# Expert stage of a fused attention, feed-forward and expert kernel: gate copies moved to the sum, the first turn of u behind four products, the split of the next expert in other places, its loads released chunk by chunk

**Trace summary.** The page is one execution under the profiler, slowest core; times in us unless marked ns, Lnnn a source line. Parts: engine busy times, 40 slices in busy tenths (PEclk is TensorE's granted clock), DMA queues, the critical chain, the costliest instruction groups (busy, mean ns, idle before and its releaser), DMA issues. The chain is left out here.

```text
span 497.3 us, 10298 instructions
## 1 busy us (share of the span) xinstructions
PE 457.2 (92%) x3478; PEld 393.9 (79%) x3479; DVE 224.5 (45%) x564; ACT 177.0 (36%) x462; POOL 73.1 (15%) x81
## 2 busy tenths in 40 slices
PE   1899899999999999999999999599999999997993
PEld 1588889988998999899899978377777877675772
DVE  5867834462443344343325736353222222646351
ACT  2776533434333333334213432112221222455340
POOL 0301722220011000000000001011111111110111
PEclk9999999999999999999999999799999999999998
DMA  8997124300301220200127020911111111016200
GB/s 273 331 302 244 58 63 145 124 29 28 112 28 53 63 78 27 101 1 1 39 90 297 22 103 27 358 43 43 42 42 42 42 42 37 4 38 265 112 0 2
DMA packets 20674, 46.70 MB, mean 94 GB/s; under 512 B 3756, under 2 KB 7468, under 8 KB 20640
## 3 DMA queue, kind: packets, MB, share of 16 engines
q1 hardware_dynamic: 18240, 39.99, 23.7%
q0 software_dynamic: 2400, 6.24, 3.8%
HBM read 37.89 MB, written 9.96 MB: 96 GB/s over the span
## 5 line engine op out<-in xcount | busy, mean ns | idle before, releaser
L669 PE MATMUL bank<-x_hi,w_hi 128*128 128x256 f32 x432 | 127.4, 295 | 2.8 <-DVE w_lo L1149 1.9
L669 PE MATMUL bank<-x_hi,w_lo 128*128 128x256 f32 x432 | 122.1, 283 | 0.0
L669 PE MATMUL bank<-x_lo,w_hi 128*128 128x256 f32 x432 | 122.0, 283 | 0.0
L669 PEld LDWEIGHTS bank<-x_hi,w_hi 128*128 128x128 f32 x432 | 82.4, 191 | 7.1 <-DVE w_lo L1149 2.5
L669 PEld LDWEIGHTS bank<-x_lo,w_hi 128*128 128x128 f32 x432 | 82.6, 191 | 0.0
L669 PEld LDWEIGHTS bank<-x_hi,w_lo 128*128 128x128 f32 x432 | 82.4, 191 | 0.0
L1621 POOL TENSOR_TENSOR probs<-probs,rowinv 128x480 f32<-128x480 f32 x24 | 23.7, 988 | 189.9 <-DVE rowinv L1134 189.9
L1664 POOL DMA_INDIRECT rows<-x_rows,index_next x16 | 16.8, 1051 | 188.2 <-DVE index_next L1357 118.6
L1006 ACT ACTIVATE up<-bank 128x512 f32<-128x512 f32 x28 | 16.7, 598 | 77.7 <-PE bank L784 60.6
L970 ACT COPY h_a<-bank 128x256 f32<-128x256 f32 x36 | 13.4, 373 | 85.4 <-PE bank L669 85.4
L794 PE MATMUL pair<-e_hi,u_hi 128*128 x88 | 37.2, 423 | 6.4 <-DVE u_lo L1352 6.4
(11 more groups left out here) (241 smaller groups left out, 805.5 us busy)
## 6 DMA issues: line engine op xcount, KB each, us to landing
e_raw<-experts_dram SPq DMA_DIRECT2D x24, 512.0 KB, 7.1
w_raw<-ffn_w_dram SPq DMA_DIRECT2D x7, 768.0 KB, 13.2
v_w<-v_dram SPq DMA_DIRECT2D x24, 192.0 KB, 3.2
k_all<-k_all_dram SPq DMA_DIRECT2D x8, 400.0 KB, 4.9
q_t<-q_dram SPq DMA_DIRECT2D x24, 128.0 KB, 4.1
x_rows<-y_rows SPq DMA_DIRECT2D x12, 256.0 KB, 2.8
out_dram<-y_rows SPq DMA_DIRECT2D x12, 256.0 KB, 2.9
v_nat<-v_nat_dram SPq DMA_DIRECT2D x3, 512.0 KB, 8.3
```

The source lines that it names most:

```text
L669: mm = pe.matmul(ring_of(gr, n)[:, 0:GT], w_parts[a][:, f, (w * KD + k) * P:(w * KD + k + 1) * P], x_parts[c][:, gr % XS, k, :], start=i = ...
```

**Timings so far.**

| what | value |
| --- | --- |
| median of 3 runs | 499.88 us |
| span of the profiled execution | 497.3 us |
| TensorE busy | 457.2 us (92%) |
| VectorE busy, ScalarE busy | 224.5 us (45%), 177.0 us (36%) |
| TensorE busy share, granted clock in slice 26 of 40 (about 311 to 323 us) | 5 tenths, 7 tenths |
| one split of a chunk: high on ScalarE, low on VectorE | 1051 ns, 1219 ns (window 360 to 480 us) |

**Reference program.**

```python
def _moe2_ref(x, w_skip, w_gate, w1, w2):      # x: 1536 x 512, w1: 8 x 512 x 1024, w2: 8 x 1024 x 512
    do_compute = x @ w_skip > 0
    out = x.copy()
    xc = x[do_compute]
    logits = xc @ w_gate
    e_idx = np.argmax(logits, axis=1)
    probs = softmax(logits)
    gate_w = probs[np.arange(len(xc)), e_idx]
    y = np.zeros_like(xc)
    for e in range(E):
        mask = e_idx == e
        h = np.maximum(xc[mask] @ w1[e], 0.0)
        y[mask] = gate_w[mask, None] * (h @ w2[e])
    out[do_compute] = xc + y
    return out
```

**Change tried.** The copies `now` go from ahead of the low part of u to just ahead of the sum, in all straight blocks and in the loop. The second half of up is cut after 4 matmuls and no longer after 6, with the turn of the first half behind the cut. The flag "halfway" of the table becomes two, `alone` (the expert has one block and another expert follows) and `nears` (the block is the last but one of its expert); `nears` splits now come at the end of that block, and the chunks are shared out anew. The load of a chunk waits for the split of the same chunk of the expert before, and no longer for all eight.

```diff
-        table = place("table", [1, NB, 3], I32, "tables")
+        table = place("table", [1, NB, 4], I32, "tables")
...
+        ALL_UP, UP_FIRST, UP_REST = range(3 * KD), range(4), range(4, 3 * KD)
...
                     e = sp.value_load(expert_list[0:1, bass.ds(a, 1)], min_val=0, max_val=NE - 1)
-                    sp.wait_ge(e_lo_done, ECH * a)
                     sp.wait_ge(expert_left, a)
                     for c in range(ECH):
+                        sp.wait_ge(e_lo_done, ECH * (a - 1) + c + 1)
                         sp.dma_start(part_of(e_raw[c], set_of(a)),
...
-            def up_product(n, na, half, ks):
-                for k in ks:
-                    pe.wait_ge(e_lo_done, ECH * na + k + 1)
-                    for a, c in MM3:
-                        mm = pe.matmul(ps_up[half][:], (r_hi, r_lo)[a][:, k, :],
-                                       part_of(e_parts[c][k], set_of(na), half * 512, 512),
-                                       start=(k == 0 and a + c == 0), stop=(k == KD - 1 and a == 1))
-                if k == KD - 1:
+            def up_product(n, na, half, products):
+                for i in products:
+                    k, (a, c) = i // 3, MM3[i % 3]
+                    if i % 3 == 0:
+                        pe.wait_ge(e_lo_done, ECH * na + k + 1)
+                    mm = pe.matmul(ps_up[half][:], (r_hi, r_lo)[a][:, k, :],
+                                   part_of(e_parts[c][k], set_of(na), half * 512, 512),
+                                   start=i == 0, stop=i == 3 * KD - 1)
+                if products[-1] == 3 * KD - 1:
                     mm.then_inc(up_done, 1)
...
-                    up_product(n, na, 0, range(KD))
-                    up_product(n, na, 1, range(2))
+                    up_product(n, na, 0, ALL_UP)
+                    up_product(n, na, 1, UP_FIRST)
                     turn_up(EB + n, 0)
-                    up_product(n, na, 1, range(2, KD))
+                    up_product(n, na, 1, UP_REST)
...
             with act.Fori(0, MAXB) as n:
                 with act.If(n < total):
                     ends = entry(act, n, 0, 1)
-                    halfway = entry(act, n, 2, 1)
+                    alone = entry(act, n, 2, 1)
+                    nears = entry(act, n, 3, 1)
                     na = entry(act, n, 1, NE - 1)
                     relu(EB + n, 0)
                     up_hi(EB + n, 0)
                     relu(EB + n, 1)
-                    with act.If(halfway > 0):
-                        expert_hi(na, range(2))
+                    with act.If(alone > 0):
+                        expert_hi(na, range(4))
+                    with act.If(ends > 0):
+                        expert_hi(na, range(4, 5))
                     up_hi(EB + n, 1)
-                    with act.If(halfway > 0):
-                        expert_hi(na, range(2, 4))
-                    with act.If(ends > 0):
-                        expert_hi(na, range(4, 6))
                     rows_hi(EB + n + 1)
                     with act.If(ends > 0):
-                        expert_hi(na, range(6, ECH))
+                        expert_hi(na, range(5, ECH))
+                    with act.If(nears > 0):
+                        expert_hi(na, range(4))
...
-            now(0, a_slot_gate, a_index, slice(0, 1))
             up_lo(0, 0)
...
+            now(0, a_slot_gate, a_index, slice(0, 1))
             add(0)
-            now(1, a_slot_gate, a_index, slice(1, 2))
...
+            now(1, a_slot_gate, a_index, slice(1, 2))
             add(1)
...
-            now(2, a_slot_gate, a_index, slice(2, 3))
             up_lo(2, 0)
...
+            now(2, a_slot_gate, a_index, slice(2, 3))
             add(2)
...
-                    now(EB + n, slot_gate, index, bass.ds(n, 1))
                     up_lo(EB + n, 0)
-                    with dve.If(halfway > 0):
-                        expert_lo(na, range(2))
+                    with dve.If(alone > 0):
+                        expert_lo(na, range(3))
+                    with dve.If(ends > 0):
+                        expert_lo(na, range(3, 5))
                     up_lo(EB + n, 1)
-                    with dve.If(halfway > 0):
-                        expert_lo(na, range(2, 4))
                     rows_lo(EB + n + 1)
                     keep(EB + n + 1)
                     next_index(EB + n + 2)
-                    with dve.If(ends > 0):
-                        expert_lo(na, range(4, 6))
+                    now(EB + n, slot_gate, index, bass.ds(n, 1))
                     add(EB + n)
                     with dve.If(ends > 0):
                         dve.sem_inc(expert_left, 1)
-                        expert_lo(na, range(6, ECH))
+                        expert_lo(na, range(5, ECH))
+                    with dve.If(nears > 0):
+                        expert_lo(na, range(3))
```

More of the change, by code:

```diff
@@ L268, in program @@
         begins_at = place("begins_at", [1, NB], F32, "tables")
-        only_block = place("only_block", [1, NB], F32, "tables")
-        last_but_one = place("last_but_one", [1, NB], F32, "tables")
         totals_f = place("totals_f", [1, 2], F32, "tables")
@@ L749, in turn_up, with early_up @@
                 mm.then_inc(up_turned, 1)
-            def early_up(b, half, ks):
-                if half == 0:
+            def early_up(b, half, products):
+                if products[0] == 0 and half == 0:
                     pe.wait_ge(r_hi_done, b + 1)
                     pe.wait_ge(r_lo_done, b + 1)
-                for k in ks:
-                    pe.wait_ge(e_lo_done, k + 1)
-                    for a, c in MM3:
-                        mm = pe.matmul(ps_up[half][:], (r_hi, r_lo)[a][:, k, :],
-                                       part_of(e_parts[c][k], FIRST_SET, half * 512, 512),
-                                       start=(k == 0 and a + c == 0), stop=(k == KD - 1 and a == 1))
-                if ks[-1] == KD - 1:
+                for i in products:
+                    k, (a, c) = i // 3, MM3[i % 3]
+                    if i % 3 == 0:
+                        pe.wait_ge(e_lo_done, k + 1)
+                    mm = pe.matmul(ps_up[half][:], (r_hi, r_lo)[a][:, k, :],
+                                   part_of(e_parts[c][k], FIRST_SET, half * 512, 512),
+                                   start=i == 0, stop=i == 3 * KD - 1)
+                if products[-1] == 3 * KD - 1:
                     mm.then_inc(up_done, 1)
@@ L830, in _ @@
             down_unit(gr, 1, last=True)
-            early_up(0, 0, range(KD))
+            early_up(0, 0, ALL_UP)
             pe.wait_ge(y_done, TPG * GROUPS)
@@ L836, in _ @@
             mm.then_inc(turned, 1)
-            early_up(0, 1, range(2))
+            early_up(0, 1, UP_FIRST)
             turn_up(0, 0)
@@ L842, in _ @@
             mm.then_inc(logits_done, 1)
-            early_up(0, 1, range(2, KD))
+            early_up(0, 1, UP_REST)
             early_down(0, range(2))
@@ L854, in _ @@
             early_down(0, range(4, KE))
-            early_up(1, 0, range(KD))
-            early_up(1, 1, range(2))
+            early_up(1, 0, ALL_UP)
+            early_up(1, 1, UP_FIRST)
             turn_up(1, 0)
-            early_up(1, 1, range(2, KD))
+            early_up(1, 1, UP_REST)
             early_down(1, range(2))
@@ L868, in _ @@
             mm.then_inc(found_done, 1)
-            early_up(2, 0, range(KD))
-            early_up(2, 1, range(2))
+            early_up(2, 0, ALL_UP)
+            early_up(2, 1, UP_FIRST)
             turn_up(2, 0)
-            early_up(2, 1, range(2, KD))
+            early_up(2, 1, UP_REST)
             early_down(2, range(2))
@@ L1573, in _ @@
             need(m)
[L1574 to L1578, removed]
+            dve.tensor_tensor(table[:, 0:NB - 1, 2], begins_at[:, 0:NB - 1], begins_at[:, 1:NB], ALU.mult)
+            dve.scalar_tensor_tensor(table[:, 0:NB - 2, 3], begins_at[:, 1:NB - 1], 0.0,
+                                     begins_at[:, 2:NB], ALU.is_equal, ALU.mult)
             dve.tensor_scalar(table[:, :, 1], per_block[:, 1], -1.0, None, ALU.add)
@@ L1595, in _ @@
                     ends = entry(dve, n, 0, 1)
-                    halfway = entry(dve, n, 2, 1)
+                    alone = entry(dve, n, 2, 1)
+                    nears = entry(dve, n, 3, 1)
                     na = entry(dve, n, 1, NE - 1)
-                    now(EB + n, slot_gate, index, bass.ds(n, 1))
                     up_lo(EB + n, 0)
-                    with dve.If(halfway > 0):
-                        expert_lo(na, range(2))
+                    with dve.If(alone > 0):
+                        expert_lo(na, range(3))
+                    with dve.If(ends > 0):
+                        expert_lo(na, range(3, 5))
                     up_lo(EB + n, 1)
-                    with dve.If(halfway > 0):
-                        expert_lo(na, range(2, 4))
                     rows_lo(EB + n + 1)
```

**Outcome.** The kernel now needs 3.7% less time.

The changed kernel takes 481.2 us (median of 4 runs, 481.1 to 481.54) against 499.71 us for the kernel before beside it: a ratio of 0.9628, 95% interval 0.9601 to 0.9655, 18.5 us faster. The forecast was 485.4 us with a range of 483.0 to 488.5: the direction was right, and the gain was larger than the range allowed.

What follows compares the result with a forecast made beforehand. The prediction took TensorE to bound the expert stage, standing still only for u's late low part; 5.9 + 1.3 + 4.5 + 2.0 + 0.8 = 14.5 us took 499.9 to 485.4 us, range 483.0 to 488.5.

Steps and rivals of the forecast that it cites:

- term for the earlier turn: Hand-over from up to down: turning u's first half behind four matmuls takes most of about 0.2 us per undisturbed block, 2.0 us over 14.
- The straight blocks: Second straight block: copies moved behind let u's low part be ready at about 312.4 us, removing some 5.9 us of TensorE's wait.
- slow matmuls behind: Second straight block, after the wait: matmuls were slow at a granted clock of 0.7; without the wait another 1.3 us go.
- The relu, which the prediction feared: Slower case: the turn waits about 0.5 us for relu in 14 blocks, with other delays, some 505 us; chance of slower 0.02.
- The changes of expert: Three loop blocks, 5.0 us longer than undisturbed ones: moving the split to the last-but-one block's end and loading earlier gains 4.5 us.
- the last block's copies: Copies of gate and index in the last block: moving them, together with the third straight block, gives 0.8 us.
- The earlier loads: Changes of expert: loading the next expert's chunks earlier helps the split fit idle VectorE and ScalarE time, within the 4.5 us.
- the 0.8 us that it put down for small waits: Last block's copies and the third straight block: together 0.8 us gained.

**Why the prediction was right in direction and wrong in size.**

The main cause of the 18.5 us is that VectorE no longer makes TensorE wait for the low part of u, the operand with which down begins: TensorE waited 12.6 us for it in the kernel before, in 14 waits, and no such wait is left. Each of the moves, undone alone in the changed kernel, costs time: the copies of gate and index in the straight blocks 8.3 us, the copies in the loop 8.0 us (6.7 of them in the loop by the trace), the split of the next expert 4.9 us, the turn behind four matmuls 4.3 us. They add to more than 18.5 us, since the parts depend on each other.

The step of the prediction that failed is its term for the earlier turn: 2.0 us forecast, 4.3 us measured. With 4.3 in its place the sum would be 16.8 us, and 483.1 us the forecast; most of what is left to 481.2 us is 0.6 us in the loop beside the turn, 0.5 us in the straight blocks, and 0.5 us by which the medians fell more than the spans of the profiled executions (18.5 and 18.0 us).

- **The straight blocks: right.** The prediction took 5.9 us for the 6.2 us that TensorE waited while VectorE sat on the copies until a scatter landed, and 1.3 us for slow matmuls behind. With the copies alone put back there, the second block was 7.6 us longer (19.59 against 12.01 us): 6.0 us of wait and 1.6 us at the lower clock. After some 6 us without matmuls the granted clock was 0.58 from 318 to 322 us (0.50 in the kernel before), and the first six matmuls of down took 2.93 us, as in the kernel before; in the changed kernel, with no gap, the clock stays at 1.00 there and the six matmuls take 1.66 us.
- **The turn: the term that was mis-sized.** The prediction summed 2.0 us for it over 14 blocks: about 0.2 us in each undisturbed block, the wait that the profile records, of which the earlier turn should take most. With the turn behind six matmuls again and all else as changed, the kernel took 485.46 us, 4.3 us more. Two things were wrong in that step. First, the recorded wait is not the price of a late operand: it was 0.17 us a block, but the first matmul of down started 0.57 us after the last of up where 0.23 us is the rule, and the matmul behind it 0.07 us late as well, so 0.40 us a block were to be had (12.98 against 12.57 us). Second, the turn was priced by itself. Put alone into the kernel before, it gave 1.9 us. That is near the 2.0 of the forecast by coincidence, since it came otherwise: about 0.3 us in each of six undisturbed blocks, where the copies held u's low part until 0.18 us after its high part, and no gain at the changes of expert, where the chain of waits runs through the split and the copies. With those moved, the same edit gave 4.3 us.
- **The relu, which the prediction feared, did not hold the turn up.** It ended at 373.07 us, just ahead of the turn, as the prediction said. The weight load of the transposes waited for it, but they started 0.23 us after the matmul before them (372.95 to 373.18 us), the usual step.
- **The changes of expert: right, a little low.** The prediction counted 4.5 us of the 5.0 us by which the three blocks around the changes were longer than undisturbed ones. The loop gained 9.5 us in all, and 3.9 us of that is the turn's, so 5.5 us are left against 4.5 and some tenths for the last block's copies. With the split alone put back, 4.0 us of span returned (4.9 us by the medians), because low parts of two chunks stand between u's high and low parts. The earlier loads, which the prediction named as well, had no share: held back until all eight splits were done, as before, they left the time at 481.6 us.
- **A cost that the prediction did not see:** with the copies back in the loop and the rest as changed, one block took 18.46 us. The load of the next expert now starts 0.6 us after that expert's last sum, where in the kernel before it starts 3.3 us after it, and so falls on the scatter, which takes 6.96 us where it takes 2.9 us alone. With the copies moved the scatter is as slow (7.2 us) and nothing waits for it; so the move is worth more there than the blocks of the kernel before would show. That the load slows the scatter is read from the traces, and no run tested it by itself.

By place: the straight blocks gave 8.4 us, where the prediction's terms for them, with their share of the turn and half of the 0.8 us that it put down for small waits, made 8.0; the loop gave 9.5 us against 6.5, and 2.3 of the 3.0 us between are the turn's (3.9 against 1.6). How the interplay divides between the copies in the loop and the split at a change of expert stays open: each was undone alone, and not both together.

**What to carry to other kernels.**

Price a late operand by the distance from the start of the last matmul to the start of the next, against the usual distance in the same trace, and not by the wait that is recorded: here 0.17 us recorded was 0.40 us lost. Where several moves free the same hand-over, work out what ends last once all of them are made: here the turn gave 1.9 us alone and 4.3 us with the others made. A wait for a transfer to leave a buffer belongs just ahead of the instruction that writes the buffer, and not ahead of work that the bottleneck waits for.

**What the runs showed of the hardware.**

A scatter from GpSimd of one block's 256 KB took 2.2 to 2.9 us with no load beside it, and 5.1 us (kernel before) to 7.7 us (changed kernel) beside the 4 MB load of an expert from the other queue. A gap of 6 us on TensorE was followed by a granted clock of 0.50 in the kernel before (318 to 322 us), the lower of its two levels (1.2 of 2.4 GHz), and with the copies put back in the straight blocks it cost 1.6 us beyond the gap; with the copies put back in the loop a gap of 4.0 us was followed by a granted clock of 0.67 (446 to 450 us). A recorded stop of TensorE of 0.17 us came with a weight load that began only 0.03 us ahead of its matmul, where others began 0.15 to 0.24 us ahead, and the loss was 0.40 us.
